# The second network's output projection: each product in one matmul of a token tile, or in two halves of 256 columns

## The chip, the cores and the metric

One core of one Trainium2 chip (trn2) runs the kernel in one launch. The metric is the device time of that launch in microseconds, lower is better. The runs of the kernel before gave 2320.72 and 2324.89 us, median 2322.8 us.

## The reference

An attention over channels (not tokens) for two batches, and then two networks over its 12032 rows, all in fp32:

```python
B, N, C = 2, 6016, 256                       # q, k, v: [B, N, C]
qn = q / (norm(q, axis=1) + 1e-6);  kn = k / (norm(k, axis=1) + 1e-6)
s = kn.transpose(0, 2, 1) @ qn / tau         # [B, C, C]
a = softmax(s, axis=-1)                      # with a sum + 1e-9
x = (v @ a).reshape(B * N, C)

gate = sigmoid(x @ w_gate)                   # first network, d_ff 1536
x2 = (gate * (x @ w_val)) @ w_out
h = x2 @ w2_in                               # second network, d_ff 2048
out = (h - tanh(h)) @ w2_out                 # [12032, 256]
```

## The kernel before

**The first stage** reads q and k in chunks of three blocks of 128 tokens, forms k^T q for each batch in PSUM with plain fp32 matmuls (gram_chunk, line 793), sums of squares on ScalarE and VectorE, and from them the two 256 x 256 attention matrices (norms, lines 802 and 804; turned on TensorE at line 813). These matrices are folded into w_gate and w_val (fold), so that the first network works straight on v. The weights come in through GpSimd meanwhile, which splits each into a high part, rounded to the float32r type, and a low part, the rest.

**The token tiles.** The rest of the kernel, from about 110 us on, goes over 24 tiles of tokens, 12 for each batch: 11 of 512 tokens (the constant T) and one of 384 (T_END). The tokens lie along the columns of every matmul, the channels along the partitions. A bank of PSUM holds 512 fp32 columns, one tile's worth of 128 channels.

**A product** is done from high and low parts: product3 (lines 763 to 769) issues three matmuls into the same PSUM region, w_hi by x_lo, w_lo by x_hi, w_hi by x_hi. The weights are the stationary operand, 128 x 128, and the tokens the moving one. Each matmul is issued with its weights, and the records show a weight load (PEld) for each. The argument shared_bank only turns off a check of the program's builder; start clears the bank's accumulation flags before the first matmul of a sum.

**One tile** (body, lines 870 to 922) has four kinds of chunks on TensorE:
- U(j), 12 chunks: the gate and value products of 128 hidden channels, 2 x 2 x 3 = 12 matmuls, into two of the four `up` banks.
- D(t, j), 12 chunks: the first network's output projection, 2 x 3 = 6 matmuls into `x2_acc` (x_acc in the rows).
- P_(t, i), 16 chunks: the second network's input projection, 2 x 3 = 6 matmuls into one `up` bank.
- O(t, i), 16 chunks, lines 862 to 868: the second network's output projection, for each of the two halves h of the 256 output channels three matmuls into the bank acc[h]. The sum over i runs in these two banks, from start at i = 0 to stop at i = 15. The weights are WOUT2, the tokens' values G2 in three slots.

U and D alternate, then P and O alternate, O three chunks (SLOTS) behind P, and the last three O stand together at the end of the tile. Each chunk ends with one semaphore increment on its last matmul. Tile 0, the 384-token tile at the change of batches (SWITCH, which also has the folds of batch 1) and the last 384-token tile (LAST) are written out; the others run in two loops with one body's code each.

**The other engines.** For a P chunk ScalarE takes tanh of the `up` bank into func_out (line 467), VectorE subtracts it in the bank (line 665), ScalarE copies the high part into g2 (line 475) and VectorE forms the low part (line 672), which O waits for (line 863). For U chunks the same four steps make sigmoid, product, high and low part of g1. After the last O, VectorE turns acc[h] into out_sb (line 680), and the SyncE queue stores it (line 341); the next tile's first O into these banks waits for that (line 908).

In the rows the matmuls of all chunks have line 767, product3's; the tile tells them apart, and `acc<-g_lo,out_w_hi`, `acc<-g_hi,out_w_lo` and `acc<-g_hi,out_w_hi` are those of O.

Of the kernel before, what the change touches and what calls it, by code (L numbers as in the profile page):

```python
# [7 lines left out]
def attn_two_mlp_kernel(  # L8
# [40 lines left out]
    J2 = w2_in.shape[1] // P  # L49
# [7 lines left out]
    SLOTS = 3  # L57
# [23 lines left out]
    def width(tile, chunk=None):  # L81
        ahead = chunk is not None and chunk[0] == "U" and chunk[1] >= J1
        return T if tile == USUAL or ahead else T_END
# [20 lines left out]
    def nth(t, chunk, tile=USUAL):  # L104

        return t * PER_TILE + LEAD + 1 + body_chunks(tile).index(chunk)
# [18 lines left out]
    with ExitStack() as ctx:  # L125
# [41 lines left out]
        ALL = slice(None)  # L167
# [7 lines left out]
        def bank(name):  # L175
            return ctx.enter_context(nc.psum_tensor(name, [P, 512], F32))
# [4 lines left out]
        acc = [bank(f"acc{n}") for n in range(2)]  # L181
# [38 lines left out]
        for f in range(0, J1 * P, WCOLS // KC):  # L220
            for w, hi, lo in ((w_gate, gate_hi, gate_lo), (w_val, val_hi, val_lo)):
                rows = w.rearrange("(a p) f -> p a f", p=P)
                cut = slice(f, f + WCOLS // KC)
# [3 lines left out]
        for j in range(0, J1, WCOLS // C):  # L227
            cut = slice(j, j + WCOLS // C)
# [3 lines left out]
        for f in range(0, J2 * P, WCOLS // KC):  # L232
            cut = slice(f, f + WCOLS // KC)
            pieces.append((rows[:, :, cut], win_hi[:, :, cut], win_lo[:, :, cut]))
        rows = w2_out.rearrange("(a p) c -> p a c", p=P)
        for j in range(0, J2, WCOLS // C):
            cut = slice(j, j + WCOLS // C)
# [524 lines left out]
        def _(pe):  # L762
            def product3(psum, w, x, start, stop, shared_bank=False):

                (w_hi, w_lo), (x_hi_, x_lo_) = w, x
                for n, (a, b) in enumerate(((w_hi, x_lo_), (w_lo, x_hi_), (w_hi, x_hi_))):
                    mm = pe.matmul(psum, a, b, start=start and n == 0, stop=stop and n == 2,  # L767
                                   skip_group_check=shared_bank)
                return mm

            def both(pair_of, *index):
                return tuple(half[index] for half in pair_of)

            GATE, VAL, WOUT = (gate_hi, gate_lo), (val_hi, val_lo), (wout_hi, wout_lo)
            WIN, WOUT2, ATT_T = (win_hi, win_lo), (wout2_hi, wout2_lo), (att_t_hi, att_t_lo)
            X2, VT, G1, G2 = (x2_hi, x2_lo), (vt_hi, vt_lo), (g1_hi, g1_lo), (g2_hi, g2_lo)

            def cols(j):
                return slice(j * P, (j + 1) * P)
# [82 lines left out]
            def O(t, i, tile):  # L862
                pe.wait_ge(g_lo_made, nth(t, ("P", i), tile))
                cut = slice(0, width(tile))
                for h in range(KC):
                    mm = product3(acc[h][:, cut], both(WOUT2, ALL, i, cols(h)),
                                  both(G2, ALL, i % SLOTS, cut), i == 0, i == J2 - 1)
                mm.then_inc(down_made, 1)

            def body(t, tile=USUAL, first=False):  # L870
# [31 lines left out]
                for i in range(J2):  # L902
                    P_(t, i, tile)
                    if i == SLOTS:
                        if tile == SWITCH:
                            pe.wait_ge(fold_split, KC * (FOLDS + 1))
                        elif not first:
                            pe.wait_ge(out_turned, KC * t)
                    if i >= SLOTS:
                        O(t, i - SLOTS, tile)  # L910
                    if tile == SWITCH and i in [fold_after(n) for n in range(1, FOLDS)]:
                        n = [fold_after(n) for n in range(FOLDS)].index(i)
                        pe.wait_ge(w_split, PIECES + n + 1)
                        pe.wait_ge(fold_split, KC * (FOLDS + n))
                        fold(1, n)
# [5 lines left out]
                for i in range(J2 - SLOTS, J2):  # L921
                    O(t, i, tile)
# [61 lines left out]
```

## Time and profile before

| | before |
|---|---|
| median of the runs, us | 2322.8 (2320.72 and 2324.89) |
| the profiled execution, us | 2324.41 |
| its span, first to last instruction, us | 2322.6 |
| TensorE clock granted, mean | 0.998 |
| TensorE matmuls | 10332, busy 99% of the span |
| VectorE busy | 49% |
| ScalarE busy | 39% |

Rows name an engine (PE is TensorE's matmuls, PEld its weight loads, DVE VectorE, ACT ScalarE, POOL GpSimd), a line, an operation, and the tile written and those read. A group ends with its count, busy time and mean duration. Matmuls are pipelined and their ends are modelled: a matmul's duration is longer than its distance to the next one, so pitches are taken from starts. A loop pass is the time from one tile's first chunk to the next tile's.

### The profile page before, as it was taken

To read this page: it belongs to the slowest core of one execution; us is meant where nothing else is said; L and a number is where in the kernel's file an instruction comes from. 1 tells how busy PE (TensorE), PEld (TensorE's weight loads), DVE (VectorE), ACT (ScalarE), POOL (GpSimd) and SP (SyncE) were. 2 spreads that over 40 slices of the span, in tenths; PEclk is the share of its full clock that TensorE was granted. 3 is DMA by queue.
4 is the path that set the end of the run, shared out by engine and by line. 5 is a ranking of instruction groups with operands and counts; after the bars stand their busy time and mean duration, and the time that the engine had idled before them with its cause. 6 is when DMAs were issued, how large, how long until landed. Compare 5 with 4: busy or idle time off the path is not lost.

```text
span 2322.6 us, 28140 instructions
## 1 busy us (share of the span) xinstructions
PE 2304.4 (99%) x10332; PEld 1930.6 (83%) x10332; DVE 1133.8 (49%) x1639; ACT 910.0 (39%) x1548; POOL 97.6 (4%) x76
## 2 busy tenths in 40 slices
PE   9899999999999999999999999999999999999998
PEld 7788888888888888888898888888888888888888
DVE  6854545445445454454454544544544445445454
ACT  5544434334334343343343443433434434334343
POOL 3800000000000000000120000000000000000000
PEclk9999999999999999999999999999999999999999
DMA  9700010000100100001111000010010010000000
GB/s 343 247 18 10 10 18 7 11 9 9 18 9 9 18 9 9 9 7 18 36 37 17 9 9 16 2 18 9 9 18 9 9 18 3 15 9 7 9 9 7
DMA packets 211649, 61.81 MB, mean 27 GB/s; under 512 B 200224, under 2 KB 200480, under 8 KB 211616
## 3 DMA queue, kind: packets, MB, share of 16 engines
q1 hardware_dynamic: 208304, 49.31, 9.5%
q0 software_dynamic: 3312, 12.06, 1.5%
q8 instruction: 20, 0.33, 0.1%
q14 instruction: 13, 0.11, 0.0%
HBM read 49.02 MB, written 12.32 MB: 26 GB/s over the span
## 4 chain that ended last, share of the span: by engine, by line
PE 97%; DVE 1%; DMA 1%; ACT 0%; issue 0%; SPq 0%; DVEq 0%; ACTq 0%
PE up L767 55%; PE acc L767 23%; PE x_acc L767 17%; PE x_acc L793 2%; DMA qk_in<-in_k 1%; DVE sq_sum L563 0%; ACT up L422 0%; DVE logits L607 0%; DVE norm L595 0%; SPq L324 0%; DVE norm L600 0%; DVE gate_w_lo L636 0%; DVE norm L591 0%; DVE norm L599 0%; DVE up L665 0%
## 5 line engine op out<-in xcount | busy, mean ns | idle before, releaser
L665 DVE TENSOR_TENSOR up<-up,func_out 128x512 f32<-128x512 f32 (+1 forms) x672 | 463.1, 689 | 657.6 <-ACT func_out L467 652.8
L467 ACT ACTIVATE func_out<-up 128x512 f32<-128x512 f32 (+1 forms) x672 | 396.0, 589 | 850.4 <-PE up L767 850.4
L672 DVE TENSOR_TENSOR g_lo<-up,g_hi 128x512 fp32r<-128x512 f32 (+1 forms) x672 | 457.0, 680 | 372.8 <-ACT g_hi L475 369.8
L475 ACT ACTIVATE g_hi<-up 128x512 fp32r<-128x512 f32 (+1 forms) x672 | 396.4, 590 | 432.9 <-DVE up L665 432.3
L767 PE MATMUL up<-x_lo,in_w_hi 128*128 128x512 f32 (+1 forms) x768 | 295.4, 385 | 0.7 <-DVE x_lo L657 0.7
L767 PE MATMUL acc<-g_lo,out_w_hi 128*128 128x512 f32 (+1 forms) x768 | 295.3, 385 | 0.3 <-DVE g_lo L672 0.3
L767 PE MATMUL up<-x_hi,in_w_hi 128*128 128x512 f32 (+1 forms) x768 | 295.3, 385 | 0.0
L767 PE MATMUL up<-x_hi,in_w_lo 128*128 128x512 f32 (+1 forms) x768 | 295.3, 384 | 0.0
L767 PE MATMUL acc<-g_hi,out_w_hi 128*128 128x512 f32 (+1 forms) x768 | 295.3, 384 | 0.0
L767 PE MATMUL acc<-g_hi,out_w_lo 128*128 128x512 f32 (+1 forms) x768 | 295.3, 384 | 0.0
L767 PE MATMUL up<-vt_lo,gate_w_hi 128*128 128x512 f32 (+1 forms) x576 | 222.1, 386 | 0.0
L767 PE MATMUL up<-vt_hi,gate_w_hi 128*128 128x512 f32 (+1 forms) x576 | 221.9, 385 | 0.0
L767 PE MATMUL up<-vt_hi,gate_w_lo 128*128 128x512 f32 (+1 forms) x576 | 221.9, 385 | 0.0
L767 PE MATMUL up<-vt_hi,val_w_lo 128*128 128x512 f32 (+1 forms) x576 | 221.9, 385 | 0.0
L767 PE MATMUL up<-vt_hi,val_w_hi 128*128 128x512 f32 (+1 forms) x576 | 221.9, 385 | 0.0
L767 PE MATMUL up<-vt_lo,val_w_hi 128*128 128x512 f32 (+1 forms) x576 | 221.9, 385 | 0.0
L767 PE MATMUL x_acc<-g_lo,out_w_hi 128*128 128x512 f32 (+1 forms) x576 | 221.5, 385 | 0.2 <-DVE g_lo L672 0.2
L767 PE MATMUL x_acc<-g_hi,out_w_hi 128*128 128x512 f32 (+1 forms) x576 | 221.4, 384 | 0.0
L767 PE MATMUL x_acc<-g_hi,out_w_lo 128*128 128x512 f32 (+1 forms) x576 | 221.4, 384 | 0.0
L767 PEld LDWEIGHTS up<-x_lo,in_w_hi 128*128 128x128 f32 x768 | 144.2, 188 | 28.8 <-issue 1.0
L767 PEld LDWEIGHTS acc<-g_lo,out_w_hi 128*128 128x128 f32 x768 | 144.2, 188 | 28.1 <-issue 0.6
L767 PEld LDWEIGHTS up<-x_hi,in_w_lo 128*128 128x128 f32 x768 | 144.2, 188 | 27.6
(122 smaller groups left out, 2121.6 us busy)
## 6 DMA issues: line engine op xcount, KB each, us to landing
v_in<-in_v SPq DMA_DIRECT2D x176, 64.0 KB, 2.2
out_rows<-out_sb SPq DMA_DIRECT2D x176, 64.0 KB, 1.8
qk_in<-in_q SPq DMA_DIRECT2D x29, 384.0 KB, 4.3
qk_in<-in_k SPq DMA_DIRECT2D x29, 384.0 KB, 6.2
w_stage<-in_moe_w_out POOLq DMA_DIRECT2D x4, 512.0 KB, 4.4
w_stage<-in_moe_w_gate POOLq DMA_DIRECT2D x3, 512.0 KB, 6.7
out_sb<-in_moe_w_val POOLq DMA_DIRECT2D x3, 512.0 KB, 7.4
out_sb<-in_moe_w_out POOLq DMA_DIRECT2D x3, 512.0 KB, 4.7
```

What stands on the lines that cost most here:

```text
L467: act.activation(func_out[:, half, cut], src[:, cut], func).then_inc(func_made, 1)
L475: act.activation(hi[:, i % SLOTS, cut], product_bank(kind, i)[:, cut], ACT.Copy).then_inc(g_hi_made, 1)
L665: dve.tensor_tensor(bank_cut, bank_cut, func_out[:, half, cut], ALU.mult if kind == "U" else ALU.subtract).then_inc(prod_made, 1)
L672: dve.tensor_tensor(lo[:, i % SLOTS, cut], product_bank(kind, i)[:, cut], hi[:, i % SLOTS, cut].bitcast(F32), ALU.subtract).then_inc(g_lo_ ...
L767: mm = pe.matmul(psum, a, b, start=start and n == 0, stop=stop and n == 2, skip_group_check=shared_bank)
L793: mm = pe.matmul(gram[b][:, h * C:(h + 1) * C], qk_in[:, buf, 1, s, cols(h)], qk_in[:, buf, 0, s, :], start=first and s == 0 and h == 0, s ...
```

## The change

Each of O's products is split along the tokens: a matmul over the whole width (512 or 384 columns) becomes two, over the first and the second half of it (256 or 192 columns), in the same bank. For each h the three matmuls of the first half are issued, then the three of the second. The start flag is set only on the first half of chunk 0; its matmul clears the flags of the whole bank, and the second half's first matmul finds them clear. Waits, increments, the order of the chunks and all other products are unchanged.

```diff
@@ -862,9 +862,12 @@
             def O(t, i, tile):
                 pe.wait_ge(g_lo_made, nth(t, ("P", i), tile))
                 cut = slice(0, width(tile))
-                for h in range(KC):
-                    mm = product3(acc[h][:, cut], both(WOUT2, ALL, i, cols(h)),
-                                  both(G2, ALL, i % SLOTS, cut), i == 0, i == J2 - 1)
+                half = width(tile) // 2
+                for h in range(KC):
+                    for part in (slice(0, half), slice(half, 2 * half)):
+                        mm = product3(acc[h][:, part], both(WOUT2, ALL, i, cols(h)),
+                                      both(G2, ALL, i % SLOTS, part),
+                                      i == 0 and part.start == 0, i == J2 - 1, shared_bank=True)
                 mm.then_inc(down_made, 1)
```

## Rows read from the trace of the kernel before

**Rows 1.** The page: engines, busy us (share) x count; instruction queues, packets, MB
```profile
PE 2304.4 (99%) x10332; PEld 1930.6 (83%) x10332; DVE 1133.8 (49%) x1639; ACT 910.0 (39%) x1548; POOL 97.6 (4%) x76
...
q8 instruction: 20, 0.33, 0.1%
q14 instruction: 13, 0.11, 0.0%
```

**Rows 2.** Waits: who waited for whom, us in total, times, longest us
```profile
ACT func_out L467 <- PE up L767: 850.4, 640, 6.1
...
PE x_acc L793 <- DMA qk_in<-in_k: 5.7, 5, 3.3
...
PE acc L813 <- DVE att L621: 4.6, 1, 4.6
...
PE up L767 <- DVE x_lo L657: 0.7, 1, 0.7
...
PE acc L767 <- DVE g_lo L672: 0.3, 1, 0.3
```

**Rows 3.** Busy time by stretches: one loop pass
```profile
core 0: us, PE busy (x) PEld busy (x) DVE busy (x) ACT busy (x) POOL busy (x), PEclk, DMA share, GB/s
...
262.43:354.91 92.48, 92.48 (x409) 76.60 (x409) 43.50 (x65) 35.22 (x60) 0.00 (x0) 1.00 0.07 12
```

**Rows 4.** Chain that ended last: start us, us, what; 512 columns, then 384
```profile
210.75 5.44 PE acc L767 x24
...
1184.35 1.04 PE acc L767 x6
1185.39 1.04 PE up L767 x6
```

**Rows 5.** Groups by line and form: busy us, mean ns, idle; and O's loads, ns min/median/max
```profile
L767 PE MATMUL acc<-g_lo,out_w_hi 128*128 128x512 f32 x704 | 273.9, 389 | 0.0
...
L767 PE MATMUL acc<-g_lo,out_w_hi 128*128 128x384 f32 x64 | 21.5, 335 | 0.3 <-DVE g_lo L672 0.3
...
L767 PEld LDWEIGHTS acc<-g_lo,out_w_hi x768: 186/188/188, 177.7 to 2315.4; 128*128 128x128 f32 x192
```

**Rows 6.** Timeline: start us, us, what; short matmuls' loads, and the last tile's
```profile
117.63 0.30 PEld L804 LDWEIGHTS x_acc<-ones,expd 128*128 128x128 f32 x2
...
117.74 0.30 PEld L804 LDWEIGHTS x_acc<-ones,expd 128*128 128x128 f32 x2
...
117.85 0.19 PEld L804 LDWEIGHTS x_acc<-ones,expd 128*128 128x128 f32 x1
117.97 0.19 PEld L767 LDWEIGHTS up<-vt_lo,gate_w_hi 128*128 128x128 f32 x1
...
118.08 0.19 PEld L767 LDWEIGHTS up<-vt_hi,gate_w_lo 128*128 128x128 f32 x1
...
1153.34 0.25 PEld L813 LDWEIGHTS acc<-ident,att 128*128 128x128 f32 x2
...
1153.66 0.19 PEld L767 LDWEIGHTS up<-vt_lo,gate_w_hi 128*128 128x128 f32 x1
...
1153.77 0.19 PEld L767 LDWEIGHTS up<-vt_hi,gate_w_lo 128*128 128x128 f32 x1
...
2315.05 0.33 PE L767 MATMUL acc<-g_lo,out_w_hi 128*128 128x384 f32 x1
2315.05 0.19 PEld L767 LDWEIGHTS acc<-g_hi,out_w_lo 128*128 128x128 f32 x1
2315.22 0.33 PE L767 MATMUL acc<-g_hi,out_w_lo 128*128 128x384 f32 x1
```

**Rows 7.** The first stage's products: in the chain, and their group by form
```profile
9.39 21.25 PE x_acc L793 x96
...
L793 PE MATMUL x_acc<-qk_in 128*128 128x256 f32 x376 | 88.3, 396 | 5.9 <-DMA qk_in<-in_k 5.7
```

## The prediction

> **What bounds the kernel now.** I read the page's first part first: TensorE is busy 99% of the span, VectorE 49%, ScalarE 39% [rows 1]. A matmul's end is modelled, so the busy share alone proves little; the table of waits decides. ScalarE waits 850 us in sum for TensorE's up-products, while TensorE itself waits 5.7 us for the first loads of q and k, 4.6 us once for the attention matrix, 0.7 us once for the low part of x2, and 0.3 us once for the low part of g2 [rows 2]. The stretch table says the same of one loop pass: 92.48 us long, all 92.48 busy on TensorE, 43.5 on VectorE, 35.2 on ScalarE, clock 1.00 [rows 3]. A full pass has 408 matmuls (12 up-chunks of 12, 12 down-chunks of 6, 16 of 6 and 16 of 6; the row shows one more that reaches in), and 92.48 / 408 = 226.7 ns: one unbroken stream. So the end of the kernel is a sum of matmul pitches, and whatever the change adds to the pitch of a product is added to the time.
>
> **What one matmul costs.** The mean of a group (389 ns) is latency, not pitch: starts matter. The chain of waits has 24 output-projection matmuls of 512 columns in 5.44 us, 226.7 ns each, and six of 384 columns in 1.04 us, 173.3 ns each [rows 4]. The difference, 53.4 ns for 128 columns, is 0.417 ns a column: one column per cycle at 2.4 GHz, the level that a granted clock of 1.00 means. What is left is 226.7 - 213.3 = 13.4 ns and 173.3 - 160.0 = 13.3 ns. Two widths give the same rest, so I take 13.3 ns as a fixed cost of each matmul with its weight load.
>
> The second limit is the load. Each matmul has a load of its own (10332 of each [rows 1]); one takes 188 ns in the records [rows 5], but starts as soon as the matmul before starts (both at 2315.05, the next matmul at 2315.22 [rows 6]), so at a 173 ns pitch loads overlap in the records. How close they can come is seen only where matmuls are very short. The one-column matmuls have loads at 117.63, 117.74, 117.85 and 117.97, and two loads of the kind at issue follow at 117.97 and 118.08; the 128-column turns of the attention matrix have 1153.34 to 1153.66 and then 1153.77, three steps and one [rows 6]. That is 0.11 us per load, everything included. My pitch for a matmul of N columns is therefore the larger of N/2.4 + 13.3 ns and 110 ns.
>
> **The change, part by part.** Only the output projection of the second network changes: 2 halves of the model width x 16 chunks x 3 partial products = 96 matmuls a tile. They become 192 of half the width. Nothing else leaves or moves: the columns streamed, the waits and the one increment at the end of the chunk stay.
> - The 22 tiles of 512 tokens: 704 x 3 = 2112 matmuls [rows 5]. Before 226.7 ns; after two of 256 columns, 106.7 + 13.3 = 120.0 ns each (above the load's 110), 240.0 together. 2112 x 13.3 ns = 28.1 us.
> - The two tiles of 384 tokens: 64 x 3 = 192 matmuls. Before 173.3 ns; the halves have 192 columns, 80.0 + 13.3 = 93.3 ns, less than the load's 110, so the load sets the pitch: 220 ns. 192 x 46.7 ns = 9.0 us.
> - The start flag only on the first half of a bank, and the shared-bank argument: no instruction, 0.
> - Two halves meet with the same high weights (last of the first, first of the second). I count a load for each.
> - Instructions: 2304 more matmuls and loads. One loop body's code grows by 96 of 408 matmuls. All code of all engines came in 20 and 13 packets, 0.44 MB, over the whole span [rows 1], so the loops are not fetched again on each pass; I take 0. The shortest pitch held over a long stretch is 173.3 ns. In a pass of the changed kernel, six full and twelve half matmuls alternate: (6 x 226.7 + 12 x 120) / 18 = 155 ns on average, a little below what is shown.
> - ScalarE and VectorE keep their work. Between two of their chunks in the second network TensorE takes 6 x 13.3 = 80 ns longer, so they wait more for it, and TensorE waits no more for them.
>
> Sum: 28.1 + 9.0 = 37.1 us, none of it beside anything, since TensorE has no idle time in these stages to absorb it. The profiled execution took 2324.4 us (span 2322.6 and 1.8 around it); it gives 2361.5. It lies 1.6 above the median of 2322.8, within the 4 us that the two runs span; on the median it is 2360.
>
> **Bounds of what no row shows** (a matmul of this kind under 384 columns). From below: the load's pitch alone, 110 ns for 256 columns, with no fixed part: 2 x 110 - 226.7 = -6.7 ns, a gain. From above: the products of the first stage, in plain fp32 and not this kernel's high and low parts. They appear as two records of 256 columns, 96 records in 21.25 us, 221.4 ns each, so 443 ns a product, four times the columns and 16 ns [rows 7]. I take 120, since it comes from the two nearest rows of the same instruction on the same banks. For the 192-column half the ends are 93.3 ns (2.6 us in sum) and 336 ns (320 + 16, below); I take the load's 110.
>
> The rows show a fixed part of 13.3 ns [rows 4]. The Trainium skill ("TensorE: Matmul & The Clock Gate", Back-to-back issue gap) gives N/2.4 + 2.5 ns for a warm isolated gap, and says of small N that it leaves the weight load out. By it the change would add 2304 x 2.5 = 5.8 us (an estimate from that page) and not be measurable. The trace disagrees by 10.8 ns per matmul at both widths, so I stay with the row.
>
> **The rivals.**
> - A, a narrow product goes the slow way (slower by over 2%): below some width this kind of matmul runs as plain fp32 does, with four passes. For: the trace shows such a rate for fp32 [rows 7], and shows the fast rate for 384 and 512 columns only. Against: nothing in it ties the rate to width. The 192-column halves are the first to fall: 336 ns each, 672 - 173.3 = 499 ns x 192 = 95.8 us, and with 28.1 us for the others 123.9: 2447. It decides from 135 ns for such a half: 192 x (2 x 135 - 173.3) + 28.1 is 46.6 us, 2% of the time. If 256 columns fell too: 2 x 443 - 226.7 = 659 ns x 2112, 1.4 ms more; hardly.
> - B, the fixed part is hidden at half width (not slower): it may belong to something that only long matmuls show, so that the load's 110 ns is the pitch of both widths. 2112 x (-6.7) = -14.1 us, plus 9.0: -5, 2318. For: the one-column and 128-column rows have 110 ns in all, less than 120. Against: 13.3 ns stands unchanged at 384 and at 512. The Trainium skill's gap rule, named above, points to this side. It decides at a pitch under 113.3 ns.
> - C, load and fixed part in series: 113 ns (the slowest reading of rows 6) + 13.3 = 126.6 ns for both widths. 2112 x 26.5 = 56.0 us and 192 x 79.9 = 15.3 us: 71 us, 2394. For: 256 columns (106.7 ns) are the first where stream and load are of one length, with no slack between them. Against: in rows 6 the 0.11 us already runs from load to load, swap included.
> - D, the repeated weights are not loaded again: 768 meetings, 704 save 13.3 ns (9.4 us) and 64 save 110 - 80 = 30 ns (1.9 us): +25.8 us, 2349. Against: the program names the weights for each matmul, and before every matmul has its load. No row has the same weights twice running.
>
> **How the numbers follow.** The forecast 0.62 (own range 2352 to 2369: 118 to 122 ns per half at 256 columns, 93 to 120 ns at 192); C 0.12; A 0.13; D 0.07; B 0.04; something else, such as code fetched anew in each pass, 0.02. The range 2340 to 2400 holds the forecast, C and D, 0.81; A above and B below are left out. Two per cent, about what a measurement of this kernel can tell from no change, is 46.5 us: 2369.3 above, 2276.3 below. Slower by more: C, A, the rest and 0.03 from the upper edge of the forecast, 0.30. Faster by more: only if 256 columns went under 102 ns, 0.01. Within: 0.69.
>
> **What would show each step.** The profile after must have 12636 matmuls, and as many loads (11868 loads would be D). A full loop pass should take 92.48 + 96 x 0.0133 = 93.76 us, and the tail of 48 halves in the chain, where 24 stood, 5.76 us for 5.44. A chunk of a 384-token tile becomes 12 halves in 1.32 us, for six matmuls in 1.04; near 4 us would be A. A loop pass of 91.8 us would be B, one of 95.0 C. TensorE's idle time must stay where it is and the waits of ScalarE for TensorE grow by about the added time. What would prove me wrong at the root: added idle time on TensorE, a granted clock below 1.00 in the loop, or a growth per half that differs between the chunks that stand between full-width products and the three in a row at the pass's end (then it is issue, not the array).

## The result, and the profile after

The changed kernel takes 2367.8 us (median of 2 runs, 2367.25 and 2368.31) against 2322.8 us: a ratio of 1.019 with a 95% interval of 1.0172 to 1.0209. A second comparison (run e10 below) gives 2368.1 us, ratio 1.0186, interval 1.0172 to 1.0200. The change makes the kernel slower by 1.9%, and both intervals reach up to 2%; 1.6% was forecast. The profiled executions differ by 42.8 us (2324.41 and 2367.25), their spans by 42.9 (2322.6 and 2365.5). The 45.0 us between the medians holds some scatter of the runs of before, so the working below goes by the spans.

The page after, engines and instruction queues, to be read beside [rows 1]:

```profile
PE 2348.0 (99%) x12636; PEld 2050.7 (87%) x12636; DVE 1131.6 (48%) x1639; ACT 910.2 (38%) x1548; POOL 97.6 (4%) x76
...
q8 instruction: 24, 0.39, 0.1%
q14 instruction: 13, 0.11, 0.0%
```

There are 2304 more matmuls and exactly as many more loads. VectorE's and ScalarE's work is as before. Only four more packets of code came in over the whole span, so no loop fetches its code on each pass.

The waits after, beside [rows 2]:

```profile
ACT func_out L467 <- PE up L767: 866.4, 640, 6.4
...
ACT g_hi L475 <- PE acc L767: 262.2, 306, 0.9
ACT g_hi L475 <- DVE up L665: 196.4, 249, 1.1
...
PE x_acc L793 <- DMA qk_in<-in_k: 5.3, 4, 3.4
...
PE acc L813 <- DVE att L621: 4.4, 1, 4.4
```

TensorE waits where it waited, and no longer; its two smallest waits are still 0.7 and 0.3 us. The second line is new as a frequent wait (before, it stood there once, with 0.5 us). Ahead of copying a high part, ScalarE also waits for a free slot of g2, that is for the output projection three chunks back. That projection now ends later, so this wait is often the last; the wait for VectorE's product, which it often replaces, fell from 432.3 to 196.4 us. The three together grew by 41.8 us, about the added time. TensorE loses nothing by them, as its own waits show.

The chain that ended last, start, length, what. First two starts of a loop pass (the 36 matmuls of the first three input projections), then an output chunk and the input chunk behind it, the run at the pass's end with the up-chunks behind it, and the last tile. They answer to [rows 3, 4]. Their halves and full matmuls are told apart by the counts: an output chunk has 12 matmuls now, an input chunk still six.

```profile
263.40 8.16 PE up L767 x36
...
357.42 8.16 PE up L767 x36
```

```profile
180.36 1.43 PE acc L767 x12
181.79 1.39 PE up L767 x6
...
211.38 5.75 PE acc L767 x48
217.13 2.75 PE up L767 x12
...
221.24 2.72 PE up L767 x12
```

```profile
2352.67 1.08 PE up L767 x6
2353.74 5.35 PE acc L767 x48
```

A pass takes 357.42 - 263.40 = 94.02 us, where it took 92.48. In the run of 48 a half of 256 columns takes 5.75 / 48 = 119.8 ns; in the last tile a half of 192 columns takes 5.35 / 48 = 111.5 ns. And one thing was not forecast: the six full matmuls behind a run of halves take 1.39 us for 1.36, and the twelve behind the run of 48 take 2.75 for 2.72. Further on it is 2.72 again.

The run at the pass's end holds four output chunks and not three: O(12) comes right behind the last input projection, and the last three follow it (48 matmuls in halves, 24 before). So a pass has 13 places where full matmuls follow halves: 12 behind a single output chunk and one behind the run of four.

Between the same points of the two chains (the first input projection of a tile) the added time is: 15.4 us over the ten passes from tile 0 on, 6.2 over the next pass and the narrow tile at the change of batches, 15.4 over ten more, 1.5 up to the last tile and 4.9 in it. That is 43.4 us; the stages ahead ended 0.6 us earlier, which leaves 42.8 of 42.9. So the 22 wide tiles have 1.54 us each, 33.9 in all, and the two narrow ones 9.5.

The timeline at one such place, TensorE's matmuls alone, one row each:

```profile
184.45 0.40 PE L767 MATMUL up<-x_lo,in_w_hi 128*128 128x512 f32 x1
184.68 0.40 PE L767 MATMUL up<-x_hi,in_w_lo 128*128 128x512 f32 x1
184.91 0.39 PE L767 MATMUL up<-x_hi,in_w_hi 128*128 128x512 f32 x1
...
185.14 0.40 PE L767 MATMUL up<-x_lo,in_w_hi 128*128 128x512 f32 x1
...
185.38 0.39 PE L767 MATMUL up<-x_hi,in_w_lo 128*128 128x512 f32 x1
...
185.61 0.39 PE L767 MATMUL up<-x_hi,in_w_hi 128*128 128x512 f32 x1
...
185.83 0.28 PE L767 MATMUL acc<-g_lo,out_w_hi 128*128 128x256 f32 x1
```

From 184.45 to 185.61 five full matmuls take 1.16 us, 232 ns each and not 226.7, and no wait is shown; the sixth takes 0.22. The mean over 117 such places in the loop passes from 262 to 1100 us, from start to start, is 233, 236, 228, 233 and 231 ns for the first five and 226.5 for the sixth. Against that the first half behind a full matmul takes 113.5 ns, and the second 119.1, for 120.0. The balance is 27 - 7 = 20 ns a place.

The trace of the kernel before has such places too, in its narrow tile at the change of batches, where products of 512 columns (the folds) stand between chunks of 384:

```profile
1187.47 2.76 PE x_acc L767 x12
1190.23 1.06 PE up L767 x6
1191.30 1.04 PE acc L767 x6
```

Twelve full matmuls behind narrower ones take 2.76 us for 2.72, and the six of 384 columns behind them 1.06 for 1.04. So the excess isn't the split's own, and it comes in the other direction as well, from 512 to 384 columns.

### The profile page after: what moved, and what is told of

It is laid out like the page before. It is cut to its first block, busy times and chain, and to the rows that moved or that the text cites. A ratio compares the mean times of both kernels' runs of the same rounds, so it can differ in the third digit from the quotient of the medians.

```text
span 2365.5 us, 32748 instructions
## 1 busy us (share of the span) xinstructions
PE 2348.0 (99%) x12636; PEld 2050.7 (87%) x12636; DVE 1131.6 (48%) x1639; ACT 910.2 (38%) x1548; POOL 97.6 (4%) x76
## 4 chain that ended last, share of the span: by engine, by line
PE 97%; DVE 1%; issue 1%; DMA 0%; ACT 0%; SPq 0%; DVEq 0%; ACTq 0%
PE up L767 54%; PE acc L767 24%; PE x_acc L767 17%; PE x_acc L793 2%; DMA qk_in<-in_k 0%; DVE sq_sum L563 0%; ACT up L422 0%; DVE logits L607 0%; DVE norm L594 0%; DVE expd L578 0%; DVE gate_w_lo L636 0%; DVE norm L591 0%; DVE norm L599 0%; DVE up L665 0%; PE acc L813 0%
## 5 line engine op out<-in xcount | busy, mean ns | idle before, releaser
L767 PE MATMUL acc<-g_hi,out_w_hi 128*128 128x256 f32 (+1 forms) x1536 | 433.6, 282 | 0.0
L767 PE MATMUL acc<-g_hi,out_w_lo 128*128 128x256 f32 (+1 forms) x1536 | 433.4, 282 | 0.0
L767 PE MATMUL acc<-g_lo,out_w_hi 128*128 128x256 f32 (+1 forms) x1536 | 431.3, 281 | 0.3 <-DVE g_lo L672 0.3
L767 PEld LDWEIGHTS acc<-g_lo,out_w_hi 128*128 128x128 f32 x1536 | 293.6, 191 | 13.0 <-issue 0.6
L767 PEld LDWEIGHTS acc<-g_hi,out_w_lo 128*128 128x128 f32 x1536 | 293.6, 191 | 11.2
L767 PEld LDWEIGHTS acc<-g_hi,out_w_hi 128*128 128x128 f32 x1536 | 293.7, 191 | 0.0
```

## The experiments

Two theories stood after the result. Theory 1: each added matmul costs the fixed 13.3 ns, and something is paid where full matmuls follow a run of narrower ones. Theory 2: each added matmul simply costs more, 16.0 ns (1.54 us / 96). Beside them stood what the 13.3 ns is, and whether the load or the issue of instructions sets a limit. The pass length is read from the chain in each run, between two like chunks a pass apart. Most runs rest on one profiled execution each; the unbroken stream makes that enough, as the passes of five runs show (last section). In the diffs below, "..." marks lines that are left out. The expectations of e2, e3 and e8 go by 14 such places a pass in the changed kernel or by 19 ns each; it is 13 and 20 ns, which changes no choice between the theories.

**e1, only the wide tiles have halves.**

```diff
-                    for part in (slice(0, half), slice(half, 2 * half)):
+                    for part in ((slice(0, half), slice(half, 2 * half)) if tile == USUAL else (cut,)):
```

> Only the 512-token tiles have halves, the two 384-token tiles are as before. Span of the changed kernel 2365.5 us. If the 192-column halves cost what the changed kernel's chain shows (about 4.7 us a tile), the span is 2356.0 us, and the loop pass stays at 94.02 us. If part of what the loop passes gained came from elsewhere (code, queues), the pass changes too.

Span 2355.7 us, pass 94.02; 2359.6 us in the median of 4 runs, ratio 1.0158 (1.0141 to 1.0175). The difference of the spans, 2365.5 - 2355.7 = 9.8 us, is what the two narrow tiles cost: nearly a quarter of the change for a twelfth of its matmuls.

**e2, only the first output half is split.**

```diff
-                    for part in (slice(0, half), slice(half, 2 * half)):
+                    for part in ((slice(0, half), slice(half, 2 * half)) if h == 0 else (cut,)):
```

> Only the first output half h = 0 is split, 48 more matmuls a pass in place of 96. The loop pass of the changed kernel grew by 1.54 us, 1.28 of it by 96 x 13.3 ns, 0.26 is left. Theory 1, the rest is paid where a run of halves is followed by full matmuls (14 such places a pass, 19 ns each; here 16): 92.48 + 0.64 + 0.30 = 93.42 us. Theory 2, the rest is paid by each half (16.0 ns per added matmul): 92.48 + 0.77 = 93.25 us.

The chain of e2:

```profile
450.67 8.16 PE up L767 x36
...
544.07 8.16 PE up L767 x36
```

544.07 - 450.67 = 93.40 us. Theory 1 said 93.42, theory 2 said 93.25. Half the added matmuls keep more than the whole of the excess (0.28 us over 48 x 13.3 ns, for 0.26 with 96). The places are 16 here, and in three of them only three full matmuls follow before the next halves. Each lies inside a chunk, between h = 0 and h = 1, where there is no wait and no increment; so the excess doesn't come from the semaphores at a chunk's end.

**e3, the input projection in halves too.**

```diff
-                cut = slice(0, width(tile))
+                half = width(tile) // 2
...
-                    mm = product3(up[i % 4][:, cut], both(WIN, ALL, kc, cols(i)),
-                                  both(X2, ALL, kc, cut), kc == 0, kc == KC - 1)
+                    for part in (slice(0, half), slice(half, 2 * half)):
+                        mm = product3(up[i % 4][:, part], both(WIN, ALL, kc, cols(i)),
+                                      both(X2, ALL, kc, part), kc == 0 and part.start == 0,
+                                      kc == KC - 1, shared_bank=True)
```

> The second network's input projection is split too, 192 more matmuls a pass. Theory 1 (13.3 ns per added matmul, and 19 ns where a run of halves is followed by full ones, here once a pass): 92.48 + 2.56 + 0.02 = 95.06 us a pass. Theory 2 (16.0 ns per added matmul): 92.48 + 3.07 = 95.55 us. If the issue of instructions or their fetch has a limit between 120 and 155 ns a matmul, which a long run of halves alone would meet, the pass is over 96 us.

The chain of e3, the end of the output projection in two passes, and two chunks between:

```profile
498.67 5.76 PE acc L767 x48
...
593.73 5.76 PE acc L767 x48
```

```profile
464.11 1.44 PE acc L767 x12
465.55 1.44 PE up L767 x12
```

593.73 - 498.67 = 95.06 us, theory 1's number; theory 2 is half a microsecond off. In a stream of halves alone each takes 120.0 ns, and the excess is gone but for one place a pass. The span is 2398.0 us; the ratio of the medians is 1.0325 (1.0308 to 1.0343). Twice the added matmuls do not double the 42.9 us, they add 32.5 more.

**e3b, the input projection in halves and the output projection whole.** The diff is e3's, on the kernel before.

> The input projection in halves, the output projection at full width. 96 more matmuls a pass, and 13 places where a run of halves is followed by full matmuls. Theory 1: 92.48 + 1.28 + 0.25 = 94.0 us, as the output projection alone. If the excess over 13.3 ns per matmul is a matter of the output projection's banks or slots: 93.76 us.

The chain of e3b:

```profile
493.45 5.47 PE acc L767 x24
...
587.47 5.47 PE acc L767 x24
```

587.47 - 493.45 = 94.02 us, the changed kernel's pass to the hundredth. Now it is the full output matmuls that pay: 1.39 us for six, and 5.47 for the 24 at the end, which took 5.44. There are 13 places again. Which of the two products is narrow, with its banks and slots, does not matter.

**e8, only the last of a chunk's six matmuls in halves.** The diff is against the kernel before.

```diff
-                    mm = product3(acc[h][:, cut], both(WOUT2, ALL, i, cols(h)),
-                                  both(G2, ALL, i % SLOTS, cut), i == 0, i == J2 - 1)
...
+                    for n, (a, x) in enumerate(((w_hi, g2_lo), (w_lo, g2_hi), (w_hi, g2_hi))):
+                        parts = (slice(0, half), slice(half, 2 * half)) if (h, n) == (1, 2) else (cut,)
+                        for part in parts:
...
```

> Only the last of the output projection's six matmuls in a chunk is split, so every run of halves has two matmuls, and 16 are added a pass. If the 19 ns at the change from halves to full width is paid by any run of halves, however short: 92.48 + 0.21 + 16 x 0.019 = 93.00 us. If it builds up over a run of halves: near 92.48 + 0.21 = 92.69 us.

The chain of e8:

```profile
444.85 8.16 PE up L767 x36
...
459.89 1.39 PE up L767 x6
...
537.87 8.16 PE up L767 x36
```

537.87 - 444.85 = 93.02 us. A run of two halves leaves the same 1.39 us behind it as a run of twelve: the excess doesn't build up. Sixteen added matmuls cost 0.54 us a pass, 34 ns each, where in a long stream they cost 13.3; the rest is again 20 ns at each of the 16 places.

**e4, an uneven cut, 384 + 128 columns.**

```diff
-                half = width(tile) // 2
...
-                    for part in (slice(0, half), slice(half, 2 * half)):
+                most = width(tile) - 128
...
+                    for part in (slice(0, most), slice(most, width(tile))):
```

> The same number of matmuls as in the changed kernel, cut unevenly: 384 + 128 columns in the wide tiles, 256 + 128 in the narrow ones. If a weight load can run only while the matmul before it streams and takes 111 ns, a 128-column matmul takes 111: 173.3 + 111 = 284 ns a pair, a pass of 92.48 + 96 x 0.0577 = 98.0 us. If the load's own delay is the 93 ns seen at the first half after a full matmul: 267 ns, 96.3 us. If loads run further ahead, only the sum of columns and fixed parts counts, 240 ns as with equal halves, 93.8 to 94.0 us.

The chain of e4:

```profile
464.76 8.16 PE up L767 x36
472.92 1.67 PE acc L767 x12
474.59 1.45 PE up L767 x6
...
510.36 6.85 PE acc L767 x48
...
563.56 8.16 PE up L767 x36
```

The matmuls come in threes: three of 384 columns, then three of 128. 6.85 us for 24 of each is 285.4 ns for one of each, the first of the three readings, 173.3 + 111 ns. What the loads lack beside three short matmuls isn't made up beside the three long ones. The pass is 563.56 - 464.76 = 98.80 us, 0.8 over the 98.0 of that reading, and the six full matmuls behind a chunk take 1.45 us. The timeline there has a weight load that starts late:

```profile
474.37 0.19 PEld L767 LDWEIGHTS up<-x_lo,in_w_hi 128*128 128x128 f32 x1
474.43 0.45 PE L767 MATMUL up<-x_lo,in_w_hi 128*128 128x512 f32 x1
474.48 0.19 PEld L767 LDWEIGHTS up<-x_hi,in_w_lo 128*128 128x128 f32 x1
474.72 0.40 PE L767 MATMUL up<-x_hi,in_w_lo 128*128 128x512 f32 x1
```

The full matmul starts at 474.43. The load for the next one starts at 474.48, 0.11 us after the load before it (474.37), and the next matmul comes 0.29 us after the first and not 0.23.

**e9, the same cut with the 128 columns first.** The diff is against e4.

```diff
-                most = width(tile) - 128
...
-                    for part in (slice(0, most), slice(most, width(tile))):
+                    for part in (slice(0, 128), slice(128, width(tile))):
```

> The uneven cut in the other order, 128 columns first, then 384 (256 in the narrow tiles). With 384 first the pass took 98.80 us, 0.8 more than 98.0 from 284 ns a pair, and the first full matmul after a chunk lasted 0.29 us to the next, its successor's load having begun 0.05 us late. If that lag is the excess, a chunk that ends with a 384-column matmul hides it: 98.0 to 98.1 us. If the excess is paid for each change of width, the pass stays at 98.8 us.

The chain of e9:

```profile
466.02 8.16 PE up L767 x36
474.19 1.71 PE acc L767 x12
475.90 1.39 PE up L767 x6
...
511.43 6.89 PE acc L767 x48
...
564.60 8.16 PE up L767 x36
```

564.60 - 466.02 = 98.58 us, between the two: neither expectation holds whole. The order takes the input chunk from 1.45 back to the 1.39 us of equal halves, so the 0.06 us there goes with the late load. But the output chunk is longer (1.71 us for 1.67), so most of the 0.06 has only moved: the two chunks take 3.10 us together for 3.12. And the 1.39 stays where no load is late. The late load and the excess are two things.

**e7, pieces of 128 columns.**

```diff
-                half = width(tile) // 2
...
-                    for part in (slice(0, half), slice(half, 2 * half)):
+                    for part in [slice(n, n + 128) for n in range(0, width(tile), 128)]:
```

> Output projection in pieces of 128 columns: 4 per product in the wide tiles, 3 in the narrow. If the load's interval of 111 ns is the only limit: 4 x 111 = 444 ns for 226.7, a pass of 92.48 + 96 x 0.2173 = 113.3 us, span about 2323 + 459 + 31 = 2813 us. If the issue of instructions is slower than that over a long run, the pitch is over 111 ns. If narrow products went the slow way (four passes), 4 x 53.3 + 16 = 229 ns each and a pass of 158 us.

The chain of e7:

```profile
454.32 10.67 PE acc L767 x96
464.99 2.83 PE up L767 x12
...
511.34 8.16 PE up L767 x36
...
625.28 8.16 PE up L767 x36
```

10.67 / 96 = 111.1 ns a matmul over an unbroken run of 96, of which the columns are 53.3. The pass is 625.28 - 511.34 = 113.94 us for the 113.3 expected, the span 2825.6 for 2813; most of the rest is again at the changes of width (2.83 us for twelve full matmuls). So 111 ns is a floor on the pitch, the issue of instructions sets none above it, and the four passes of plain fp32 (229 ns) are excluded. A rate between, up to 97.7 ns of columns, would hide under the floor. In e4 the first two of three 128-column matmuls start 0.06 us apart (474.15 and 474.21), since the loads are not behind yet there, so the floor is not in the issue of matmuls; whether it is the load's own time or the issue of loads, no run separates.

**e5, each weight block used for both halves in succession.**

```diff
-                    for part in (slice(0, half), slice(half, 2 * half)):
-                        mm = product3(acc[h][:, part], both(WOUT2, ALL, i, cols(h)),
...
+                    w_hi, w_lo = both(WOUT2, ALL, i, cols(h))
+                    for n, (a, x) in enumerate(((w_hi, g2_lo), (w_lo, g2_hi), (w_hi, g2_hi))):
+                        for part in (slice(0, half), slice(half, 2 * half)):
+                            mm = pe.matmul(acc[h][:, part], a, x[:, i % SLOTS, part],
...
```

> Same halves, other order: each weight block is used for both halves one right after the other, so the same weights follow each other 96 times a pass. If every matmul pays for its own load and swap, the pass stays at 94.02 us and the loads at 12636. If the fixed 13.3 ns is the change of the weights and falls away where they repeat, the pass is 94.02 - 96 x 0.0133 = 92.74 us.

The chain of e5:

```profile
451.60 8.16 PE up L767 x36
...
545.62 8.16 PE up L767 x36
```

There are 12636 loads, the pass is 545.62 - 451.60 = 94.02 us, the span 2365.6. Weights that follow themselves are loaded again here and save nothing.

**e6, the kernel before with the two banks in turn.**

```diff
-                for h in range(KC):
-                    mm = product3(acc[h][:, cut], both(WOUT2, ALL, i, cols(h)),
-                                  both(G2, ALL, i % SLOTS, cut), i == 0, i == J2 - 1)
+                for n, (w, x) in enumerate(((wout2_hi, g2_lo), (wout2_lo, g2_hi), (wout2_hi, g2_hi))):
+                    for h in range(KC):
+                        mm = pe.matmul(acc[h][:, cut], w[:, i, cols(h)], x[:, i % SLOTS, cut],
...
```

> The kernel before, full width, with the output projection's six matmuls ordered so that the two accumulation banks take turns. If the fixed 13.3 ns belongs to each matmul with its load, the pass stays at 92.48 us. If it comes from a matmul adding into the bank that the one before it is still writing, the 96 matmuls lose it: 92.48 - 1.28 = 91.20 us, and that would be faster than both kernels.

The chain of e6:

```profile
446.77 8.16 PE up L767 x36
...
539.25 8.16 PE up L767 x36
```

The pass is 539.25 - 446.77 = 92.48 us, the span 2322.0. The 13.3 ns doesn't come from two matmuls in a row adding into one bank. This order gains nothing, and no run was clearly faster than the kernel before.

**e10, the changed kernel once more.**

> The changed kernel once more, for the ratio alone: span near 2365.5 us, ratio to the kernel before between 1.017 and 1.021, the first comparison's interval.

Span 2366.9 us, pass again 94.02, ratio 1.0186 (1.0172 to 1.0200).

## Why the prediction was right, and where its sum was short

- That TensorE's stream of matmuls is the time: shown. All its waits are as before, TensorE is busy for all 94.02 us of a pass at a clock of 1.00, and 43.4 us of longer pitches, less the 0.6 us that the stages ahead ended earlier, make up the 42.9 us of span.
- 120.0 ns for a half of 256 columns: 119.8 measured in the run of 48, 120.0 in e3. The line through 384 and 512 columns, N/2.4 + 13.3 ns, holds at 256. The term of 28.1 us stands.
- 110 ns, the load's pitch, for a half of 192 columns: 111.5 in the last tile. It was read from runs of three or four short matmuls, most of another kind, and it holds over 96 of this kind (111.1 in e7). The term of 9.0 us measured 9.5 in the chain, 9.8 by e1; the tail halves give 0.6 more by the pitch (192 x 2 x 1.5 ns).
- What was short is the sum of the parts at the wide tiles: 28.1 us for 33.9. The step that failed priced the split matmuls alone ("Nothing else leaves or moves") and left the full matmuls behind them at 226.7 ns. 13 times a pass full matmuls follow halves, and six of them then take 1.39 us for 1.36. Less what the output chunk itself is short of 1.44, that is 1.54 - 1.28 = 0.26 us a pass, 20 ns a place, 5.7 us over 22 tiles. e2, e3, e3b and e8 show that it goes with the number of such places, and neither with the number of halves nor with the product. The rows at 1187.47 and 1190.23 of the trace before showed the excess already (2.76 us for 2.72, 1.06 for 1.04), and the sum had no term for it.
- The prediction set a test for this, a growth that differs between the chunks that stand between full products and those in a row at the pass's end, which was to prove it "wrong at the root", with issue as the cause. The growth does differ: 12 halves and the six full matmuls behind them take 1.43 + 1.39 us, 0.10 over 2.72, which is 17 ns for each of six added matmuls, while the run of 48 and the twelve behind it take 0.34 us more, 14 ns for each of 24. But e3 runs on at 120.0 ns a matmul and e7 at 111.1 with no loss to issue, so that reading of the sign falls; the rest of the sum stands.
- "TensorE waits no more for them" was right. The forecast that ScalarE's waits for TensorE grow by about the added time holds only for ScalarE's waits taken together (41.8 us); the wait for g2's slots, which took over from the wait for VectorE, was not foreseen.
- The range of 2352 to 2369 held, but its ends do not follow from the widths given with it: 118 and 93 ns give 2112 x 9.3 + 192 x 12.7 ns = 22.1 us (2345), 122 and 120 give 36.5 + 12.8 = 49.3 us (2372). The measured time lies 1.2 us inside the upper end: with a term missing, the range held by a small margin.
- Instruction fetch at 0: right, 4 packets more.
- Rival A (narrow products go the slow way, 2447): false, 336 ns forecast for a 192-column half, 111.5 measured; at 128 columns it is 111.1 for 229 (e7). Rival B (the fixed part is hidden, 2318): false, 119.8 ns and not 110. Rival C (load and fixed part in series, 2394): false, 126.6 ns forecast for both widths, 119.8 and 111.5 measured. Rival D (repeated weights not loaded again, 2349): false by the count of loads and by e5.
- The Trainium skill's gap of N/2.4 + 2.5 ns ("TensorE: Matmul & The Clock Gate", Back-to-back issue gap), by which the change would be 5.8 us (an estimate from that page), does not fit this kernel. Here the fixed part is 13.3 ns at 512, 384 and 256 columns, each matmul with its own load; the measurement decides.
- The forecast of 2360 was 8 us low: 5.7 us is the excess at the changes of width, 0.5 the narrow tiles, and the rest scatter between the medians and the profiled executions.

What the 13.3 ns is made of stays open: e5 and e6 exclude a change of weights and the shared bank, nothing more. Why a matmul is slower behind a change of width stays open too; only the size and the place are shown.

## What to carry to other kernels

Where TensorE is the bound and never waits, price a split by pitches taken from starts, never by mean durations: here a matmul of N columns with its own weight load took the larger of N/2.4 + 13.3 ns and 111 ns, so widths under some 235 columns are paid at the load's price (an estimate, (111 - 13.3) x 2.4; measured were 512, 384, 256, 192 and 128 columns). Then count the changes of width: the same added matmul costs 13.3 ns in a stream of equals, 16 ns in this change and 34 ns where only one in six is split. That makes no split a gain: with the neighbouring product split too, the whole took 32.5 us more.

## What the runs showed of the hardware that was not expected

- Full matmuls behind halves keep a longer pitch for five matmuls (232 ns for 226.7), 0.03 us in all, whether two or 48 halves went ahead (e8, the changed kernel). Matmuls of 384 columns behind full ones pay as well (1.06 us for 1.04 in six, the kernel before), while halves behind full ones do not (120.0 ns from the third on).
- Weight loads keep 0.11 us from one to the next, and they lag behind the matmuls in a run narrower than that: in e4 the load of the next weights began 0.05 us after its full matmul, and that matmul lasted 0.29 us to the next. Three 384-column matmuls behind three of 128 don't make good what the loads lost: one of each took 285.4 ns, about the sum of 173.3 and 111.
- The passes of e3b, e5, e1, e10 and the changed kernel came out at 94.02 us each, to about 0.01 us. In an unbroken stream on TensorE a difference of some 0.01% can be read from one profile, where single executions of the kernel before ran from 2319.74 to 2325.72 us, 0.26%.
